# Inverse of squared magnitudes by VectorE's reciprocal instead of logarithm, exponential and a correcting step

## What was changed

Logarithm and exponential on ScalarE are dropped. VectorE reads the sums in PSUM and writes their reciprocal, and one product applies it to queries or keys, without a correcting step. The reads of PSUM end with the reciprocal.

```diff
-            def slot_inverse(s, lo=0, hi=3):
-                cut = slice(lo * (W // 3), hi * (W // 3))
-                act.wait(m_sm[s])
-                m = act.done(ss.activation(thirds(B_(s, 0))[:, lo:hi], sums(SETS[s], W)[:, lo:hi], ACT.Ln))
-                act.wait(m)
-                m_le[s] = act.done(ss.activation(B_(s, 1)[:, cut], B_(s, 0)[:, cut], ACT.Exp, scale=-1.0))
...
             def inverse_times(s):
-                dve.wait(m_le[s], m_sm[s])
-                m_t[s] = dve.done(tt(thirds(B_(s, 0)), sums(SETS[s], W), thirds(B_(s, 1)), ALU.mult))
-                m_read[SETS[s]] = [m_t[s], m_le[s]]
-                x, e, t = flat(AT_KQ + s * 2 * W, W), B_(s, 1), B_(s, 0)
+                dve.wait(m_sm[s])
+                x, e = flat(AT_KQ + s * 2 * W, W), B_(s, 1)
+                m = dve.done(vv.reciprocal(thirds(e), sums(SETS[s], W)))
+                m_read[SETS[s]] = [m]
                 vv.wait_ge(s_qk[s], 16)
-                m = dve.done(stt(out=x, in0=x, scalar=-1.0, in1=e, op0=ALU.mult, op1=ALU.mult))
-                dve.wait(m, m_t[s])
-                m_kx[s] = dve.done(stt(out=x, in0=t, scalar=2.0, in1=x, op0=ALU.subtract, op1=ALU.mult))
+                dve.wait(m)
+                m_kx[s] = dve.done(tt(x, x, e, ALU.mult))
...
-            slot_inverse(0)
             slot_squares(1)
...
-            slot_inverse(1)
             slot_squares(2)
             inverse_times(0)
             slot_sum(2)
             inverse_times(1)
-            slot_inverse(2)
...
-            slot_inverse(3, 0, 2)
             scan(4 * TI - 4, 4 * TI)
...
             slot_squares(3, 2, 3)
             slot_sum(3, 2, 3)
-            slot_inverse(3, 2, 3)
```

More of the change, by code:

```diff
@@ L385, in build @@
                     for i in range(SL - 1)]
-            m_s2, m_sm, m_le, m_t, m_kx, m_prod, m_cut = ({} for _ in range(7))
+            m_s2, m_sm, m_kx, m_prod, m_cut = ({} for _ in range(5))
             TI = TS // 2
```

## What the kernel has to compute

```python
mag = np.sqrt(a_re * a_re + a_im * a_im)
scale = np.minimum(mag, 0.999) / (mag + 1e-06)
a_re_n, a_im_n = (a_re * scale, a_im * scale)
for t in range(S):                      # S = 768, D = 48, batch 2, 8 heads
    ar, ai = (a_re_n[:, :, t, :, None], a_im_n[:, :, t, :, None])
    new_re = ar * S_re - ai * S_im
    new_im = ar * S_im + ai * S_re
    kv = np.einsum('bhd,bhe->bhde', k[:, :, t], v[:, :, t])
    S_re, S_im = (new_re + kv, new_im)
    y[:, :, t] = np.einsum('bhd,bhde->bhe', q[:, :, t], S_re)
...
logits = x @ w_gate                     # 1536 x 384, 8 experts
h = np.maximum(np.einsum('ecd,edf->ecf', disp, w1), 0.0)
y = np.einsum('ecf,efd->ecd', h, w2)
...
return (a * b @ w_out)                  # a = x @ w_a, b = x @ w_b, d_ff = 1536
```

## Where the time went without the edit

| | |
|---|---|
| median of 3 executions | 579.58 us (579.22 to 579.63) |
| profiled execution, its own time | 581.37 us |
| its span in the profile | 580.1 us |
| mean granted TensorE clock | 0.969 |
| PE busy | 538.8 us (93%) |
| DVE busy | 368.5 us (64%) |
| ACT busy | 291.4 us (50%) |
| POOL busy | 50.7 us (9%) |

### Profiler output for the unedited kernel

How to read it: one execution, slowest core, us unless ns; L and a number is a source line. 1 busy time by engine, 2 the same in 40 slices (tenths; PEclk the granted TensorE clock), 3 DMA queues, 4 the chain that set the end, 5 groups by cost and what they waited for, 6 DMA issues and landing times.

```text
span 580.1 us, 10203 instructions
## 1 busy us (share of the span) xinstructions
PE 538.8 (93%) x3744; PEld 479.8 (83%) x3745; DVE 368.5 (64%) x898; ACT 291.4 (50%) x679; POOL 50.7 (9%) x63
## 2 busy tenths in 40 slices
PE   0499697889999999999999999999999999999996
PEld 0277365589999989999999998888888888888886
DVE  5998999979889888988888876453321121122121
ACT  5656449656546567878777765443231121311212
POOL 1000000001121233000000000530020000200002
PEclk9967699999999999999999999999999999999999
DMA  8999012589323136656775648620010000100001
GB/s 320 275 391 344 7 52 113 164 234 311 101 65 91 33 113 224 225 196 242 258 248 193 235 126 74 164 83 0 1 54 1 0 1 0 57 0 1 1 0 54
DMA packets 46321, 73.27 MB, mean 126 GB/s; under 512 B 16520, under 2 KB 38792, under 8 KB 45384
## 3 DMA queue, kind: packets, MB, share of 16 engines
q1 hardware_dynamic: 44360, 67.97, 37.6%
q0 software_dynamic: 1920, 4.75, 2.6%
HBM read 55.76 MB, written 16.97 MB: 125 GB/s over the span
## 4 chain that ended last, share of the span: by engine, by line
PE 85%; DVE 8%; ACT 4%; issue 1%; DMA 1%; POOL 0%; DVEq 0%; POOLq 0%; ACTq 0%
PE psum L1359 26%; PE psum L1332 12%; PE psum L1108 11%; PE psum L1165 11%; PE psum L886 4%; PE psum L701 4%; PE psum L837 3%; PE psum L279 3%; PE psum L888 3%; PE psum L280 3%; DVE region L424 2%; PE psum L483 1%; DVE region L371 1%; PE psum L461 1%; DVE queries L424 1%; PE psum L1066 1%
## 5 line engine op out<-in xcount | busy, mean ns | idle before, releaser
L1374 DVE TENSOR_TENSOR ga<-ga,psum 128x512 f32<-128x512 f32 x36 | 24.8, 688 | 129.2 <-PE psum L1359 129.2
L1378 ACT ACTIVATE gh<-ga 128x512 fp32r<-128x512 f32 x36 | 22.8, 632 | 82.4 <-DVE ga L1374 82.4
L1372 ACT ACTIVATE ga<-psum 128x512 f32<-128x512 f32 x36 | 21.5, 598 | 73.5 <-PE psum L1359 73.5
L279 PE MATMUL psum<-region,ident 128*128 128x384 f32 (+1 forms) x42 | 26.5, 727 | 31.9 <-ACT region L289 22.6
L1165 PE MATMUL psum<-hh,w2h 128*128 128x224 f32 x192 | 53.8, 280 | 0.2 <-issue 0.2
L1108 PE MATMUL psum<-xh,w1h 128*128 128x224 f32 x192 | 52.8, 275 | 0.0
L1108 PE MATMUL psum<-xh,w1l 128*128 128x224 f32 x192 | 52.7, 275 | 0.0
L1108 PE MATMUL psum<-xl,w1h 128*128 128x224 f32 x192 | 52.7, 274 | 0.0
L1165 PE MATMUL psum<-hh,w2l 128*128 128x224 f32 x192 | 52.7, 274 | 0.0
L1165 PE MATMUL psum<-hl,w2h 128*128 128x224 f32 x192 | 52.6, 274 | 0.0
L1332 PE MATMUL psum<-woh,gh 128*128 128x384 f32 x144 | 48.3, 336 | 0.4 <-DVE gl L1380 0.4
(11 more groups left out here) (198 smaller groups left out, 1453.6 us busy)
## 6 DMA issues: line engine op xcount, KB each, us to landing
raw<-w SPq DMA_DIRECT2D x14, 1536.0 KB, 6.6
sorted_x<-region SPq DMA_DIRECT2D x8, 579.0 KB, 14.2
queries<-qk SPq DMA_DIRECT2D x4, 1152.0 KB, 25.5
xrow<-sorted_x SPq DMA_DIRECT2D x7, 579.0 KB, 6.8
region<-x_rows SPq DMA_DIRECT2D x14, 288.0 KB, 3.8
queries<-w SPq DMA_DIRECT2D x2, 1536.0 KB, 14.9
x_rows<-region SPq DMA_DIRECT2D x5, 576.0 KB, 3.3
region<-a SPq DMA_DIRECT2D x2, 1152.0 KB, 8.8
```

What stands on the lines that cost most here:

```text
L279: nc.tensor.matmul(x, ident[:], x0[:, cut], start=True, stop=False)
L1372: m = act.done(ss.activation(ga[f % 2][:], ba[:, 0:TT], ACT.Copy))
L1374: m = dve.done(tt(ga[f % 2][:], ga[f % 2][:], bb[:, 0:TT], ALU.mult))
L1378: m = act.done(ss.activation(gh[f % GB3][:], ga[f % 2][:], ACT.Copy))
```

## A guess before measuring

VectorE was taken to bound the kernel between about 58 and 121 us. Four slots at 4.2 us more give 17 us, less about 0.2 us from ScalarE, with perhaps one or two for TensorE's clock: 597.5 us, between 592 and 608.

## Measured

Run time went up by 3.6%.

The changed kernel takes 600.09 us (median of 8, 599.06 to 602.72), against 579.6 us for the kernel before beside it. The ratio is 1.0361, 95% interval 1.0342 to 1.0380: 20.5 us slower. Ratios and intervals come from the fast executions alone (one of the eight of before, 590.34 us, was slow), so a ratio is not exactly the quotient of two medians. The profiled execution took 599.87 us, with a span of 598.6 us.

A forecast was written before the change was run, and what follows sets the result against it.

The forecast's parts named there:

- That VectorE bounds this stretch: Between about 58 and 121 us VectorE works with almost no gap, and the chain of waits runs through its three inverse operations.
- its rival: The reciprocal has a fixed start-up cost, then streams like a product: each slot saves about 1.3 us, 574.5 us; faster: 0.08.
- The price of the reciprocal from a 12-wide row: VectorE's reciprocal of 1152 elements: 4.75 ns per element above a product, about 5.5 us more, 6.8 us in all.
- ScalarE's part: ScalarE loses a logarithm and an exponential per slot, about 2.3 us; VectorE waited only 0.16 us, so path gain near 0.2 us.
- The clock: TensorE sees longer gaps during the reciprocals; a lower granted clock behind them could add one or two microseconds.
- the bare 579.6 + 17: Kernel before plus VectorE's four slots, each 8.1 us for 3.9 us, 4.2 us more: 17 us.

## Looking back

### Why the prediction was right, and which terms were off

The forecast was 597.5 us with a range of 592 to 608; the kernel takes 600.09 us, 20.5 us more than before, where 18 us were forecast.

**Main cause.** VectorE's float32 reciprocal of 1152 elements takes 7.35 us, where each of the three operations that it and one product replace took 1.35 us, or 1.3 us of the chain. It runs four times on an engine that bounds this stretch, so a slot costs 8.7 us for 3.9 us, 19.3 us in all. With a copy of 1.35 us in its place (and logarithm and exponential back on ScalarE) the kernel took 577.5 us. With 1728 more elements of it in unused reciprocals it took 611.3 us, 11.2 us more for 11.1 us of added duration.

**That VectorE bounds this stretch: right, but by a small margin.** In the trace of before it waited for others only 1.1 us between 57 and 121 us. Yet in this stretch the chain of waits ran over ScalarE and TensorE up to 76.75 us, and when VectorE's three operations of each slot were cut to two, 5.2 us in all, the stretch got only 1.5 us shorter: ScalarE's copies and TensorE's transposes then set its length. For added work the margin doesn't matter. In the changed kernel each reciprocal stands on the chain in practically full length, and what follows the last turn takes the same 457 us. Where the prediction counts what dropped operations save, as in its rival, the full saving was doubtful even if the reciprocal had been fast; no run measures that case.

**The price of the reciprocal from a 12-wide row: right in kind, 8% too small.** The prediction spread the 57 ns by which a 12-wide reciprocal exceeds a 12-wide product over 12 elements and got 4.75 ns more per element, 6.8 us in all. The measured surplus is 6.25 - 1.04 = 5.2 ns per element. The fixed parts differ a little, 228 - 12 x 6.25 = 153 ns for the reciprocal and 171 - 12 x 1.04 = 158.5 ns for the product, and spread over only 12 elements these 5.5 ns took 0.45 ns off the slope. The 0.55 us per reciprocal make 2.2 us of the sum; the product's 1.36 us for 1.3 us and some 0.1 us between the two operations are most of the rest. The Trainium skill, "VectorE: DVE Perf Modes", section "First, the fixed hardware budget", says that the reciprocal is an iterative divide in the pipe, with a repeat count of 8; it gives no time. Eight times the product's 1.04 ns would be 8.3 ns per element, an estimate from that count. The trace shows 6.25 ns, six times a product, and the measurement decides.

**The rival, a fixed start-up cost and the speed of a product behind it, with 574.5 us: wrong.** Three widths lie on one line with 0.15 us fixed. The 12-wide row alone could not decide this: 57 ns fits a fixed cost as well as 4.75 ns per element. The prediction gave 0.90 to the slower outcome on one row, stretched to 96 times its width. That the fixed parts of reciprocal and product turned out nearly equal was an assumption that held, and so partly luck.

**ScalarE's part: right to give it almost nothing.** ScalarE's busy time fell by 7.9 us. VectorE had waited 0.2 us for it, and that wait is gone; the changed kernel has in its place 0.4 us between the first reciprocal and its product.

**The clock: right in mechanism; its size at the end isn't settled.** The prediction named one or two microseconds for a lower granted clock behind TensorE's longer gaps, and its 597.5 us has 0.9 us above the bare 579.6 + 17. In the trace the clock fell from 1.00 to 0.50 in a gap of 6.2 us, and the last turn took 2.0 us longer. With unused matrix products in that gap the clock stayed at 1.00 and the turn took 5.5 us again, but the kernel gained only 0.8 us (599.3 us), within the uncertainty of both medians. Another path was nearly as long: VectorE's last products, and rows that come back from memory behind them, for which TensorE then waited 0.5 us. So the 0.9 us agrees with what was seen, but nothing and the full 2.0 us lie within the intervals too.

In the profiles there is also scatter: VectorE reaches the first slot 2.5 us earlier or later in different executions, with the granted clock of TensorE ahead of it: from 28 to 36 us it was 0.57 in the two late traces (before, and slot 3 put back) and 0.69 to 0.79 in the early ones.

### What to carry to other kernels

Count operations only after pricing each: one float32 reciprocal on VectorE costs over five products of its width at 1152 elements, so three operations for two was a loss of 4.8 us each time. Where a trace has the operation at a small width only, compare it with another operation of the same width, and treat the surplus as possibly fixed or possibly per element until a second width is measured; a surplus of a third on 12 elements was a factor of 5.4 on 1152. Added work on the engine that sets the end counts in full, while removed work counts only up to the next engine's path, here 1.5 us of 5.2 us. And a longer operation on one engine can lower the clock of another that waits for it, so look at the first stretch behind the gap too.

### What the runs showed of the hardware that was not expected

- The reciprocal's time per element, 6.25 ns, is the same from PSUM and from SBUF at 1152 elements (7347 and 7353 ns), and 228 ns at 12 and 3752 ns at 576 elements lie on the same line with 0.15 us fixed.
- In a gap of 6.2 us on TensorE the granted clock went from 1.00 to 0.50 (2.4 to 1.2 GHz). The 48 transposes behind the gap took 7.5 us for 5.5 us: they began at the lower level, 7 to a microsecond, and ended at the higher, 11 to a microsecond.
- Time given back by the last turn was not all seen at the end. With the clock kept up TensorE then waited 0.5 us for rows read back from memory, behind VectorE's products. With slot 3 put back it waited 1.4 us for such rows 25 us later, in a profiled execution that was 3.2 us slower than the median. The changed kernel shows neither wait.
